# Where VectorE rounds a weight tile within a pair's work: behind the minimum of tile 5 instead of behind that of tile 3

**Profile.** The page is one execution under the profiler, slowest core; times in us unless marked ns, Lnnn a source line. Parts: engine busy times, 40 slices in busy tenths (PEclk is TensorE's granted clock), DMA queues, the critical chain, the costliest instruction groups (busy, mean ns, idle before and its releaser), DMA issues.

```text
span 1068.3 us, 16242 instructions
## 1 busy us (share of the span) xinstructions
PE 1050.0 (98%) x5434; PEld 823.7 (77%) x5434; DVE 504.8 (47%) x977; ACT 376.9 (35%) x820; POOL 296.8 (28%) x230
## 2 busy tenths in 40 slices
PE   8999999999999999999999999999999999999998
PEld 4655565656788888888888899888888888888897
DVE  7788888887452322232322256752322322232332
ACT  5776676767422322332332233211211211211121
POOL 4244434442132122122222222322222222122222
PEclk9999999999999999999999999999999999999999
DMA  4243333331120000000000003310100100010010
GB/s 95 68 101 90 84 97 82 99 90 24 40 80 1 1 1 1 0 0 0 0 0 0 0 21 99 100 59 1 40 1 1 40 0 0 0 39 0 0 40 20
DMA packets 88614, 37.75 MB, mean 35 GB/s; under 512 B 63745, under 2 KB 82177, under 8 KB 88577
## 3 DMA queue, kind: packets, MB, share of 16 engines
q1 hardware_dynamic: 88576, 37.25, 12.8%
HBM read 32.52 MB, written 4.72 MB: 35 GB/s over the span
## 4 chain that ended last, share of the span: by engine, by line
PE 90%; DVE 4%; ACT 3%; issue 2%; SPq 0%; DMA 0%; ACTq 0%; DVEq 0%; POOL 0%
PE hid L824 37%; PE y L878 37%; PE score L627 5%; PE turn L640 4%; PE acc L659 3%; ACT prob L313 2%; DVE total_eps L481 2%; PE acc L649 1%; PE score L587 1%; DVE prob L492 1%; PE turn L587 1%; ACT prT L324 1%; PE turn L605 0%; DMA z_in<-in_z_prev 0%; DVE total_inv L486 0%
## 5 line engine op out<-in xcount | busy, mean ns | idle before, releaser
L953 POOL TENSOR_TENSOR g_lo<-g_raw,g_hi 128x512 fp32r<-128x512 f32 (+1 forms) x160 | 193.8, 1211 | 611.5 <-ACT g_hi L936 611.5
L936 ACT ACTIVATE g_hi<-g_raw 128x512 fp32r<-128x512 f32 (+1 forms) x160 | 94.6, 591 | 389.6 <-PE y L878 341.3
L824 PE MATMUL hid<-x_hi,w_hi 128*128 128x512 f32 (+1 forms) x480 | 176.8, 368 | 0.0
L824 PE MATMUL hid<-x_hi,w_lo 128*128 128x512 f32 (+1 forms) x480 | 176.6, 368 | 0.0
L824 PE MATMUL hid<-x_lo,w_hi 128*128 128x512 f32 (+1 forms) x480 | 176.6, 368 | 0.0
L989 DVE TENSOR_SCALAR part<-hid,alpha_in 128x512 f32<-128x512 f32 (+1 forms) x80 | 55.8, 697 | 240.2 <-PE hid L824 240.2
L983 DVE TENSOR_SCALAR part<-hid 128x512 f32<-128x512 f32 (+1 forms) x80 | 51.0, 637 | 183.7 <-PE hid L824 183.1
L930 ACT ACTIVATE part<-part,half_col 128x512 f32<-128x512 f32 (+1 forms) x80 | 54.7, 684 | 158.3 <-DVE part L983 158.0
L824 PEld LDWEIGHTS hid<-x_hi,w_hi 128*128 128x128 f32 x480 | 90.5, 189 | 15.5 <-ACT prob L313 0.2
L824 PEld LDWEIGHTS hid<-x_hi,w_lo 128*128 128x128 f32 x480 | 90.5, 189 | 15.1
L824 PEld LDWEIGHTS hid<-x_lo,w_hi 128*128 128x128 f32 x480 | 90.4, 188 | 15.2
(11 more groups left out here) (100 smaller groups left out, 1695.6 us busy)
## 6 DMA issues: line engine op xcount, KB each, us to landing
w_stage<-in_moe_w_in SPq DMA_DIRECT2D x20, 256.0 KB, 2.8
w_stage<-in_moe_w_out SPq DMA_DIRECT2D x20, 256.0 KB, 3.0
q_in<-in_q SPq DMA_DIRECT2D x32, 128.0 KB, 2.4
k_in<-in_k SPq DMA_DIRECT2D x32, 128.0 KB, 2.4
v_in<-in_v SPq DMA_DIRECT2D x32, 128.0 KB, 2.4
out<-w_stage SPq DMA_DIRECT2D x4, 1024.0 KB, 4.2
w_raw<-in_moe_w_in SPq DMA_DIRECT2D x12, 256.0 KB, 2.8
w_raw<-in_moe_w_out SPq DMA_DIRECT2D x12, 256.0 KB, 2.9
```

The costliest lines, as they stand in the source:

```text
L824: mm = pe.matmul(hid[:, f % RING, 0:size(b)], wgt[:, at], x[:, c, 0:size(b)], start=c == 0 and wgt is hi and x is x_hi, stop=c == KC - 1 a ...
L936: act.activation(g_hi[:, f % G_RING, 0:t], g_raw[:, f % 2, 0:t], ACT.Copy)\
L953: pool.tensor_tensor(g_lo[:, f % G_RING, 0:t], g_raw[:, f % 2, 0:t], g_hi[:, f % G_RING, 0:t].bitcast(F32), ALU.subtract)\
```

**Timings so far.**

| | value |
|---|---|
| time of the profiled execution | 1070.11 us |
| span | 1068.3 us |
| PE busy | 1050.0 us, 98% |
| DVE busy | 504.8 us, 47% (7 or 8 tenths over the attention) |
| POOL busy | 296.8 us, 28% |
| chain that ended last | PE 90%, DVE 4%, ACT 3%, issue 2% |
| DVE total_eps L481 on that chain | 2% |
| DVE minimum of tile 5 (128x384, L470), mean | 549 ns |
| DVE minimum of tile 6 (128x448, L470), mean | 613 ns |
| DVE rounding (CAST, 128x1024, L508), mean | 684 ns |

**Reference program.**

```python
def _attn_ref(q, k, v, M_prev, z_prev, beta):
    scores = scale * np.matmul(q, k.transpose(0, 1, 3, 2))
    scores = np.where(causal, -1000000000.0, scores)
    scores = scores - scores.max(-1, keepdims=True)
    a = np.exp(scores)
    a /= a.sum(-1, keepdims=True) + 1e-09
    local = np.matmul(a, v)
    q_p = phi(q)                      # phi(x) = where(x > 0, x, exp(x) - 1) + 1
    mem_ret = np.einsum('bhsd,bhde->bhse', q_p, M_prev)
    mem_norm = np.einsum('bhsd,bhd->bhs', q_p, z_prev)[..., None] + 1e-06
    g = 1.0 / (1.0 + np.exp(-beta))[None, :, None, None]
    return g * mem_ret / mem_norm + (1 - g) * local
# x = attention output as (2304, 512); then, in each layer, (act(x @ w_in)) @ w_out
```

**Patch.** In a pair's work on VectorE, the call of `round_weights` moves from between the minima of tiles 3 and 4 to the end, behind the minimum of tile 5. No other engine's program is changed.

```diff
                         lows(p + 1, 2)
                         lows(p + 1, 3)
-                        if weights:
-                            round_weights(p - 2)
                         lows(p + 1, 4)
                         guards(p + 1, 0)
                         inverts(p + 1, 0)
                         scales(p + 1, next_hp, 0)
                         lows(p + 1, 5)
+                        if weights:
+                            round_weights(p - 2)
```

**After the run.** The kernel now needs 2.0% more time.

The changed kernel takes 1091.72 us (median of 4 runs, 1090.74 to 1092.5); the kernel before took 1070.19 us beside it (1069.71 to 1070.51). The ratio is 1.0201, 95% interval [1.0188, 1.0213]: 21.5 us slower. The forecast was slower, but with 1084.0 us and an upper bound of 1090.0 us.

A forecast was written before the change was run, and what follows sets the result against it. The prediction took TensorE to run the attention almost without a gap, with one 0.86 us wait per pair. A net loss of 1.2 us in each of twelve pairs, 14 us on 1070.06, gave 1084.0 us, range 1074.0 to 1090.0.

The forecast's parts named there:

- The hold: In attention, VectorE's small SBUF instructions stand still while GpSimd runs a tensor_tensor: four-column add 1.40 us, two-column 0.17.
- The wait that goes: Before TensorE's first transpose group: the add takes about 0.2 us, scaling ends near 147.5, the 0.86 us wait vanishes.
- The wait that comes: Before TensorE's second transpose group: add and tile 4's scaling held, TensorE waits from 151.44 to about 153.5, losing 2.05 us.
- The sum: Per pair, 2.05 us lost and 0.86 gained, net 1.2 us; twelve pairs rounding weights give 14 us on 1070.06.
- The step that failed: On VectorE, everything behind the wait (minimum of tile 7, make_norm) moves by the same 1.2 us, so nothing catches up.
- The way to the other side: Two-column add and tile 4's scaling not held or slipping between GpSimd's instructions: 10 us gained, 1059.8 us; faster chance 0.12.

**Why the prediction had the right direction and too small a size.**

The main cause of the 21.5 us: in each of twelve pairs of heads GpSimd's weight subtraction (2.35 us) and the product by z behind it (1.53 us) now fall on VectorE's work for tiles 4 and 5 of the scores, an add and two scalings. TensorE waits 1.9 us for that, ahead of its second group of transposes, in place of 0.86 us ahead of the first; and behind every second of these waits its granted clock falls from 1.00 to 0.50 for a little over 3 us. In the two traces the pairs grow by 22.6 us, of which the waits make 12.9 us and the clock 9.7 us.

**The hold.** The whole argument rests on one reading of the kernel before: VectorE's small SBUF instructions stand still while GpSimd runs a tensor_tensor. The traces show it for the add and for the scalings. In each of the twelve pairs with weights the four-column add began 0.98 to 1.05 us behind the start of the subtraction, took 1.32 to 1.41 us and ended 0.02 to 0.03 us behind the subtraction's end; the first scaling began 0.31 to 0.43 us behind the start of the product by z, took 1.16 to 1.28 us and ended 0.05 us behind that product's end. In these pairs of the changed kernel GpSimd is idle beside both, and they take 0.17 and 0.31 us. The means between 65 and 250 us (mean ns behind the comma), first before, then after:

```profile
L481 DVE TENSOR_SCALAR total_eps<-total 128x4 f32<-128x4 f32 x11 | 15.1, 1369 | 1.3 <-ACT prob L313 0.8
L492 DVE TENSOR_SCALAR prob<-prob,total_inv,rest 128x64 f32<-128x64 f32 x11 | 13.3, 1212 | 1.0
```

```profile
L481 DVE TENSOR_SCALAR total_eps<-total 128x4 f32<-128x4 f32 x10 | 1.7, 170 | 1.2 <-ACT prob L313 0.8
L492 DVE TENSOR_SCALAR prob<-prob,total_inv,rest 128x64 f32<-128x64 f32 x10 | 3.1, 314 | 0.9
```

The rounding too took longer beside the product by z, 1.29 us instead of 0.68, in the kernel before with `times_z` ahead of the subtraction. "Small SBUF instructions" is too wide all the same: the reciprocal between the add and the first scaling began 0.1 us behind the start of the product by z and took 0.18 us, as it did beside an idle GpSimd in the changed kernel. The forecast needed the hold for the add and the scalings alone.

**The wait that goes.** The prediction said that VectorE's add on the row sums of tiles 0 to 3 (four columns) and the scalings of these tiles would no longer stand still for GpSimd, and TensorE would lose its 0.86 us wait. It did: the add went from 1.40 to 0.17 us, the four scalings from 2.03 to 1.18 us, and no wait is left there.

**The wait that comes.** It said that the subtraction would hold the add for tiles 4 and 5 (two columns) and the product by z the scaling of tile 4, and that TensorE would wait 2.05 us. Measured: the add takes 2.13 us instead of 0.17 and ends with the subtraction, the two scalings take 1.63 us instead of 0.83 and end 0.57 us behind the product by z, and the wait is 1.90 to 1.93 us, in the last pair 2.02. Three runs bear this out. With only the subtraction's start delayed to the new place and the rounding at the old one, the kernel took 1075.8 us, 5.8 us more than the kernel before; both holds were there, and the wait was 1.3 us. The rounding's own 0.6 us, which now stands ahead of GpSimd's work, makes the rest of the wait. With the product by z ahead of the subtraction in the changed kernel, the scalings were free again (0.83 us) and the time fell to 1071.8 us. With the rounding ahead of the minimum of tile 0, so that the subtraction falls on instructions that read PSUM, and VectorE's work that the product by z waits for moved behind the minimum of tile 5, the kernel took 1063.6 us beside 1070.0 before. The minimum of tile 4, which reads PSUM, took the same 0.49 us during the subtraction of the kernel before as it did in the changed kernel without one.

**The sum.** The prediction had 1.2 us net in each of twelve pairs, 14 us. The waits alone cost 1.07 us a pair, 12.9 us. This term was nearly right.

**The step that failed.** The prediction said that everything behind the wait moves by the same 1.2 us. That took TensorE's speed for given and put its clock at nothing, without a reason. The clock had stood at 1.00 through the attention of the kernel before, but the waits in the pairs of the weights were only 0.85 to 0.95 us there. Behind six of the twelve waits of 1.9 us the granted clock was 0.50 for a little over 3 us, and those pairs took 19.53 us instead of 17.91: a term of 9.7 us that the sum did not have. When the wait was filled with two needless products, without making VectorE any earlier, no pair took longer than 17.92 us, the clock read 1.00 throughout, and the kernel took 1084.55 us, of which 1.5 us is the products' own cost in a pair without the long wait. So about 1083.0 us is what the changed kernel would take without the fall, an estimate from these two runs and 1.0 us from the forecast of 1084.0; by execution times the fall costs 8.7 us. The other way round, a bare wait of about 2 us put into TensorE's program in the kernel before, on top of its wait of 0.86 us, brought the clock down behind ten of twelve such waits and the time to 1117.5 us.

**The way to the other side.** The prediction gave 0.12 to a faster kernel, by way of an add and a scaling that are not held. The wait of 1.9 us or more stood in all twelve pairs.

**What stays open.** Why the clock falls behind every second wait of the changed kernel and not behind each was not settled. The length alone does not decide it. There the six waits of 1.90 and 1.91 us were followed by a fall, and the six of 1.92 to 2.02 us were not. In the kernel with the bare wait, waits of 2.1 to 2.2 us had a fall in ten of eleven cases, and the one of 1.81 us had none. Waits of 1.30 to 1.42 us, in the kernel with the late subtraction, never had one.

**What to carry to other kernels.**

When an instruction moves, place its followers on the other engines first, and ask which of their neighbours stand still while those run: here the moved rounding costs 0.68 us and its two followers on GpSimd decided the time, and the fastest version (1063.6 us) has the longer of the two under VectorE instructions that read PSUM. When a change makes a new wait on TensorE that is longer than any the kernel had, do not price it by its length alone: here 1.9 us waits cost 1.07 us net each by their length and a further 0.8 us each, on average, by the clock. Read the clock in stretches of one or a few microseconds right behind the waits, since the page's slices hide it.

**What the runs showed of the hardware.**

The two GpSimd instructions with two inputs held VectorE's add and scalings to their ends: in the pair of the changed kernel shown above, the add began 0.25 us behind the start of the 2.35 us subtraction and ended with it, after 2.13 us instead of 0.17, and the scaling of tile 4 began 0.47 us behind the start of the product by z and ended 0.18 us behind its end, after 1.24 us instead of 0.45. One with a single input did not hold the scalings to its end. In an early pair of the kernel before, GpSimd's `tensor_scalar` ran from 38.03 to 40.03. VectorE's scalings of tiles 6 and 7 began 0.46 us behind its start and were done at 39.46, 0.57 us ahead of its end:

```profile
38.03 2.00 POOL L258 TENSOR_SCALAR expneg<-q_in 128x640 f32<-128x640 f32 x1
```

```profile
38.49 0.97 DVE L492 TENSOR_SCALAR prob<-prob,total_inv,rest 128x448 f32<-128x448 f32 x2
```

Other scalings took longer beside it. In the pairs of the weights of the kernel before, the scaling of tile 8 began 0.5 us ahead of the end of this GpSimd instruction (155.64 to 157.59 in one pair). It took 0.83 us, where one that met an idle GpSimd in the changed kernel took 0.58 us, and it ended 0.3 us behind GpSimd's:

```profile
157.08 0.83 DVE L492 TENSOR_SCALAR prob<-prob,total_inv,rest 128x576 f32<-128x576 f32 x1
```

No run here shows from when to when the one-input instruction holds VectorE, if it does.

Two of VectorE's instructions were not held. The add on a single column took 0.14 us at 156.70, within that GpSimd instruction, and 0.15 us beside an idle GpSimd. The reciprocal began just behind the start of the product by z (147.17 to 148.70) in the kernel before and took 0.18 us, as in the changed kernel beside an idle GpSimd:

```profile
147.27 0.18 DVE L486 RECIPROCAL total_inv<-total_eps 128x4 f32<-128x4 f32 x1
```
